# A recurrence ahead of two expert layers: where four chunks are selected, and the order of work in the ramp-up and tile 1

**Profile.** How to read it: one execution, slowest core, us unless ns; L and a number is a source line. 1 busy time by engine, 2 the same in 40 slices (tenths; PEclk the granted TensorE clock), 3 DMA queues, 4 the chain that set the end, 5 groups by cost and what they waited for, 6 DMA issues and landing times.

```text
span 887.5 us, 15988 instructions
## 1 busy us (share of the span) xinstructions
PE 871.4 (98%) x6496; PEld 712.6 (80%) x6496; DVE 608.2 (69%) x992; ACT 414.0 (47%) x737; POOL 0.8 (0%) x10
## 2 busy tenths in 40 slices
PE   8799999999999999999999999999999999999997
PEld 7678778888888888888888888888888888888886
DVE  8899887677777777855577856556565655556563
ACT  4645544344345344433455644444544544544543
POOL 0000000000000000000000000000000000000000
PEclk7999999999999999999999999999999999999999
DMA  8655233124233212301353401001001001000001
GB/s 232 190 156 161 86 118 121 42 76 145 58 104 113 77 55 64 117 1 36 130 176 105 160 1 72 37 0 72 36 1 72 36 1 72 36 0 1 36 1 38
DMA packets 32430, 67.31 MB, mean 76 GB/s; under 512 B 3296, under 2 KB 19040, under 8 KB 30816
## 3 DMA queue, kind: packets, MB, share of 16 engines
q1 hardware_dynamic: 32080, 66.18, 23.0%
q10 hardware_dynamic: 272, 0.05, 0.0%
HBM read 47.74 MB, written 18.48 MB: 75 GB/s over the span
## 4 chain that ended last, share of the span: by engine, by line
PE 89%; DVE 7%; issue 2%; ACT 2%; DMA 0%; SPq 0%; ACTq 0%; DVEq 0%
PE ps L540 41%; PE ps L503 41%; PE ps L346 2%; PE ps L435 1%; PE ps L387 1%; PE ps L420 1%; DVE w_hl L495 1%; DVE h_sb L554 1%; DVE dec_sb L295 1%; DVE g_hl L570 1%; DVE kx_sb L304 1%; DVE am_sb L360 1%; DVE dec_sb L308 1%; DVE g_sb L559 0%; DMA raw_sb<-raw 0%
## 5 line engine op out<-in xcount | busy, mean ns | idle before, releaser
L503 PE MATMUL ps<-x_hl,w_hl 128*128 128x512 f32 x1728 | 424.1, 390 | 6.4 <-ACT a_sb L550 4.9
L540 PE MATMUL ps<-g_hl,w_hl 128*128 128x512 f32 x1728 | 428.2, 392 | 0.0
L503 PEld LDWEIGHTS ps<-x_hl,w_hl 128*128 128x128 f32 x1728 | 323.7, 188 | 76.7 <-issue 4.2
L540 PEld LDWEIGHTS ps<-g_hl,w_hl 128*128 128x128 f32 x1728 | 321.2, 188 | 70.1
L566 ACT ACTIVATE g_hl<-g_sb 128x512 fp32r<-128x512 f32 x192 | 120.6, 628 | 145.7 <-DVE g_sb L559 141.4
L570 DVE TENSOR_TENSOR g_hl<-g_sb,g_hl 128x512 fp32r<-128x512 f32 x192 | 132.0, 687 | 63.6 <-ACT g_hl L566 63.6
L583 DVE TENSOR_SCALAR a_sb<-h_sb 128x512 f32<-128x512 f32 x96 | 41.0, 427 | 140.0 <-ACT h_sb L577 140.0
L577 ACT ACTIVATE h_sb<-ps,bias 128x512 f32<-128x512 f32 x96 | 66.1, 688 | 120.5 <-PE ps L503 120.5
L591 ACT ACTIVATE h_sb<-a_sb 128x512 f32<-128x512 f32 x96 | 60.7, 633 | 66.3 <-DVE a_sb L586 66.3
L550 ACT ACTIVATE a_sb<-ps,bias 128x512 f32<-128x512 f32 x96 | 65.7, 684 | 41.2 <-PE ps L503 40.7
L554 DVE SCALAR_TENSOR_TENSOR h_sb<-a_sb 128x512 f32<-128x512 f32 x96 | 65.9, 687 | 20.4 <-ACT a_sb L550 20.3
(11 more groups left out here) (70 smaller groups left out, 302.9 us busy)
## 6 DMA issues: line engine op xcount, KB each, us to landing
w_raw<-w SPq DMA_DIRECT2D x32, 384.0 KB, 3.3
raw_sb<-raw SPq DMA_DIRECT2D x22, 448.0 KB, 4.7
x_dram<-o_hl SPq DMA_DIRECT2D x6, 1536.0 KB, 5.2
x_hl<-x_dram SPq DMA_DIRECT2D x6, 1536.0 KB, 6.8
raw_sb<-raw SPq DMA_DIRECT2D x22, 228.4 KB, 3.4
v_sb<-v_in SPq DMA_DIRECT2D x24, 192.0 KB, 3.1
out<-o_hl SPq DMA_DIRECT2D x18, 256.0 KB, 2.1
x_dram<-y_sb SPq DMA_DIRECT2D x44, 96.0 KB, 2.1
```

The costliest lines, as they stand in the source:

```text
L503: mm = pe.matmul(ps[:, bank, :], w_hl[:, j, a, k * P:(k + 1) * P], x_hl[:, slot, c, k, :], start=k == 0 and i == 0, stop=k == KT - 1 and i ...
L540: mm = pe.matmul(ps[:, O_BANK + k, :], w_hl[:, j, a, DM + k * P:DM + (k + 1) * P], g_hl[:, m % 3, c, :], start=j == 0 and i == 0, stop=j = ...
```

**Timings so far.**

| | us |
|---|---|
| median of 3 runs | 889.64 (889.34 to 889.67) |
| the profiled execution | 889.36, span 887.5 |
| mean granted TensorE clock | 0.992 |
| TensorE busy | 871.4 (98%) |
| VectorE busy | 608.2 (69%) |
| ScalarE busy | 414.0 (47%) |

**Computes.**

```python
def _attn_ref(q, k, v, alpha):                       # (4, 8, 768, 48), fp32
    for t in range(S):
        state = alpha[:, :, t, :, None] * state + einsum('bhd,bhe->bhde', k[:, :, t], v[:, :, t])
        y[:, :, t] = einsum('bhd,bhde->bhe', q[:, :, t], state)

def _moe_ref(x, w_in, w_out):                        # x (3072, 384), w_in (384, 2048)
    h = x @ w_in
    g = where(h >= 1, h, where(h <= -1, 0, (h + 1) ** 2 / 4))
    return g @ w_out

def _moe2_ref(x, w_in, w_out):
    h = x @ w_in
    return (h * cos(h)) @ w_out

x = y.transpose(0, 2, 1, 3).reshape(B * S, H * D)
return _moe2_ref(_moe_ref(x, ...), ...)
```

**Patch.** Chunks 0 and 1 are now laid out on TensorE too, as chunks 2 and 3 were, and the first pair's stores and load through DRAM are gone; the thirds stand between the matmuls of the following chunks. With that, y of chunks 2 and 3 lies in `y_sb`, and the buffer that the pair's load used is free earlier. Two filler matmuls stand behind the first scores and in chunk 0. Loads of the ramp-up are issued after earlier loads have landed. On VectorE the low parts of chunks 2 and 3 come ahead of the state decay, and the scan for chunk 5 moves from before the first gate into step 0. In tile 0's 16 steps (m < 16) ScalarE runs the guards first, then the copy of g, then kt and y.

```diff
 WARM_UP = 21
-FILL = 0
+FILL = 2
 BOUND = 1e20
...
 STEP_MASK = {s + 2: g for g, s in STARTS.items()}
-PREP_X = {s - (2 if g <= EASY + 1 else 3): g for g, s in STARTS.items() if g > FIRST + 1}
+PREP_X = {max(s - (2 if g <= EASY + 1 else 3), 0): g for g, s in STARTS.items() if g > FIRST}
 PREP_P = {s - (1 if g <= EASY + 1 else 2): g for g, s in STARTS.items() if g > FIRST}
...
-        y_late = g_sb[0:ROWS, :, :].rearrange("r c (p j t) -> r c p j t", p=PAIRS, j=2)
-
-        def y_of(g):
-            return (y_late if PICKED <= g < FIRST else y_sb)[:, :, :, g % 2, :]
...
         def x_landed(s, ht):
-            return 16 * (ht + 1 if s is rep or ht == 0 else ht)
-
-        def sp_load_raw(sp, g):
-            if g >= FIRST:
+            return 16 * (ht + 1 if s is rep else ht - 1)
+
+        def sp_load_raw(sp, g, part=None):
+            if g >= FIRST and part != 1:
                 sp.wait_ge(sem["qi"], raw_gone(g) + 1)
                 sp.wait_ge(sem["gd"], GUARDS * (raw_gone(g) + 1))
-            sp.dma_start(raw_d(g), raw[g, :, 0:D_COLS]).then_inc(raw_landed("la", g)[0], 16)
-            sp.dma_start(raw_kq(g), raw[g, :, D_COLS:]).then_inc(raw_landed("lb", g)[0], 16)
+            if part != 1:
+                sp.dma_start(raw_d(g), raw[g, :, 0:D_COLS]).then_inc(raw_landed("la", g)[0], 16)
+            if part != 0:
+                sp.dma_start(raw_kq(g), raw[g, :, D_COLS:]).then_inc(raw_landed("lb", g)[0], 16)
...
             sp.wait_ge(s["x1st"], stored)
-            if ht >= 1:
+            if ht >= (1 if s is rep else 3):
                 sp.wait_ge(s["xlo"], x_split(s, ht - 1))
...
         def picked(g):
-            return ps[:, O_BANK + g - PICKED, 0:DM].rearrange("q (k c t) -> q k c t", k=KT, c=2)
+            return ps[:, O_BANK + g % 2, 0:DM].rearrange("q (k c t) -> q k c t", k=KT, c=2)
...
             pe.wait_ge(sem["pick_set"], 2)
+            if g >= 2:
+                pe.wait_ge(sem["xlo"], g - 1)
             for k in tiles:
...
                     col = 96 + P * k - 96 * p
-                    i = pe.matmul(picked(g)[:, k, :, :], pick_sb[:, col:col + P], y_of(g)[:, :, p, :],
+                    i = pe.matmul(picked(g)[:, k, :, :], pick_sb[:, col:col + P], y_sb[:, :, p, g % 2, :],
                                   start=k == 0 and p == 0, stop=p == KT)
...
         def act_pick_hi(act, g):
-            act.wait_ge(sem["pick"], g - PICKED + 1)
+            act.wait_ge(sem["pick"], g + 1)
             act.activation(chunk_of(x_hl[:, 0, 0, :, :], g), picked(g), ACT.Copy).then_inc(sem["xhi"], 1)
...
         def dve_pick_lo(dve, g):
-            dve.wait_ge(sem["xhi"], g)
+            dve.wait_ge(sem["xhi"], g + 1)
             dve.tensor_tensor(chunk_of(x_hl[:, 0, 1, :, :], g), picked(g), chunk_of(x_hl[:, 0, 0, :, :].bitcast(F32), g),
...
         def side(g, h, c):
-            return h if PICKED <= g < FIRST else h ^ c
+            return h if g < FIRST else h ^ c
...
             act.wait_ge(sem["y"], g + 1)
-            if g >= FIRST and g % 2 == 0:
-                act.wait_ge(sem["x1st"], 64 * (g // 2 - 1))
-            act.activation(y_of(g), y_banks, ACT.Copy, accum_out=g_part[:, 0, g:g + 1])\
+            if 2 <= g < FIRST + 2:
+                act.wait_ge(sem["pick"], g - 1)
+            elif g >= FIRST + 2 and g % 2 == 0:
+                act.wait_ge(sem["x1st"], 64 * (g // 2 - 2))
+            act.activation(y_sb[:, :, :, g % 2, :], y_banks, ACT.Copy, accum_out=g_part[:, 0, g:g + 1])\
                 .then_inc(sem["ye"], 1)
...
                     act_w_hi(act, s, FT + m - (STEPS - FT + 3))
+                if later is not None and m < FT:
+                    later(act, m)
+                if m < FT:
+                    act_g_hi(act, s, m)
                 if urgent is not None:
                     urgent(act, m)
-                act_g_hi(act, s, m)
+                if m >= FT:
+                    act_g_hi(act, s, m)
                 if m in SPLIT_X:
                     act_x_hi(act, s, SPLIT_X[m])
-                if later is not None:
+                if later is not None and m >= FT:
                     later(act, m)
...
             sp_load_v(sp, 1)
-            sp_load_raw(sp, 2)
-            sp_load_raw(sp, 3)
+            sp.wait_ge(*raw_landed("lb", 1))
+            sp_load_raw(sp, 2, part=0)
+            sp.wait_ge(sem["lv0"], 16)
+            sp_load_raw(sp, 2, part=1)
+            sp.wait_ge(*raw_landed("la", 2))
+            sp_load_raw(sp, 3, part=0)
+            sp.wait_ge(*raw_landed("lb", 2))
+            sp_load_raw(sp, 3, part=1)
+            sp.wait_ge(*raw_landed("la", 3))
+            sp_load_v(sp, 2)
+            sp.wait_ge(*raw_landed("lb", 3))
             sp_load_w(sp, sem, 0)
-            sp_load_v(sp, 2)
-            sp_load_raw(sp, 4)
+            sp.wait_ge(sem["lv0"], 32)
+            sp_load_raw(sp, 4, part=0)
+            sp.wait_ge(sem["wld0"], 16)
+            sp_load_raw(sp, 4, part=1)
             sp_load_v(sp, 3)
+            sp.wait_ge(*raw_landed("lb", 4))
             sp_load_w(sp, sem, 1)
+            sp.wait_ge(sem["lv1"], 32)
             sp_load_w(sp, sem, 2)
-            for c in range(2):
-                store_y(sp, 0, c)
-            sp_load_x(sp, sem, 0, 64)
-            sp_load_raw(sp, 5)
+            sp.wait_ge(sem["wld1"], 16)
+            sp_load_raw(sp, 5, part=0)
+            sp.wait_ge(sem["wld2"], 16)
+            sp_load_raw(sp, 5, part=1)
             sp_load_v(sp, 4)
...
                         store_y(sp, ht, c)
-                    sp_load_x(sp, sem, ht, 64 * ht)
+                    sp_load_x(sp, sem, ht, 64 * (ht - 1))
                 if m in SLOT_A and SLOT_A[m] + 2 < CHUNKS:
...
         def act_later(act, m):
-            if m in PREP_X:
+            if m in PREP_X and PREP_X[m] > FIRST + 1:
                 act_guard(act, PREP_X[m], 0)
...
                         act_guard(act, g + 1, i)
+                    if g >= 1:
+                        act_pick_hi(act, g - 1)
                 if g == FIRST - 2:
...
                     act_w_hi(act, sem, 1)
-                    for i in range(GUARDS):
-                        act_guard(act, FIRST, i)
+                    act_guard(act, FIRST, 0)
                 act_y(act, g)
-            act_x_hi(act, sem, 0)
             act_pick_hi(act, 2)
...
             act_pick_hi(act, 3)
+            act_guard(act, FIRST, 1)
             for i in range(GUARDS):
...
                     dve_prep_x(dve, g + 2)
+                    if g >= 1:
+                        dve_pick_lo(dve, g - 1)
             dve_state_decay(dve, FIRST - 1, 1)
...
             dve_prep_p(dve, FIRST)
+            dve_pick_lo(dve, 2)
+            dve_pick_lo(dve, 3)
+            w_lo(dve, sem, 1)
             dve_state_decay(dve, FIRST, 0)
-            dve_x_lo(dve, sem, 0)
-            dve_pick_lo(dve, 2)
-            w_lo(dve, sem, 1)
-            dve_pick_lo(dve, 3)
             w_lo(dve, sem, 2)
-            dve_prep_x(dve, FIRST + 1)
             dve_mlp(dve, sem, dve_urgent, dve_later, dve_judge, dve_flag)
...
             pe_scores(pe, 0)
+            pe_busy(pe, FILL)
             for g in range(FIRST - 1):
-                pe_busy(pe, FILL)
                 pe_kv(pe, g)
                 pe_av(pe, g)
-                pe_busy(pe, FILL)
+                if g >= 1:
+                    pe_pick(pe, g - 1, (2,))
+                else:
+                    pe_busy(pe, FILL)
                 pe_kv1(pe, g)
...
                 pe_scores(pe, g + 1)
-            pe_pick(pe, 2, (0,))
+                pe_pick(pe, g, (0, 1) if g < FIRST - 2 else (0,))
             pe_kv(pe, 3)
...
             pe_kv1(pe, 3)
-            pe_busy(pe, FILL, H_BANK)
             pe_mlp(pe, sem, pe_slots, pe_flag)
```

More of the change, by code:

```diff
@@ L31 @@
 FIRST = TT // CHUNK
-PICKED = 2
 HTS = CHUNKS // 2
@@ L183, in x_split @@
         def x_split(s, ht):
-            return ht + 1 if s is rep or ht == 0 else ht + 2
+            return ht + 1 if s is rep else FIRST + ht - 1
         def x_landed(s, ht):
-            return 16 * (ht + 1 if s is rep or ht == 0 else ht)
-        def sp_load_raw(sp, g):
-            if g >= FIRST:
+            return 16 * (ht + 1 if s is rep else ht - 1)
+        def sp_load_raw(sp, g, part=None):
+            if g >= FIRST and part != 1:
                 sp.wait_ge(sem["qi"], raw_gone(g) + 1)
                 sp.wait_ge(sem["gd"], GUARDS * (raw_gone(g) + 1))
-            sp.dma_start(raw_d(g), raw[g, :, 0:D_COLS]).then_inc(raw_landed("la", g)[0], 16)
-            sp.dma_start(raw_kq(g), raw[g, :, D_COLS:]).then_inc(raw_landed("lb", g)[0], 16)
+            if part != 1:
+                sp.dma_start(raw_d(g), raw[g, :, 0:D_COLS]).then_inc(raw_landed("la", g)[0], 16)
+            if part != 0:
+                sp.dma_start(raw_kq(g), raw[g, :, D_COLS:]).then_inc(raw_landed("lb", g)[0], 16)
         def sp_load_v(sp, g):
```

**Outcome.** New time over old: 0.9952, so close to no change.

| | before | after |
|---|---|---|
| median | 889.64 us | 885.00 us (884.07 to 887.39) |
| ratio to before | | 0.9952, 95% interval 0.9937 to 0.9968 |
| profiled execution, span | 887.5 us | 882.7 us |
| TensorE busy | 871.4 us | 871.3 us |

The kernel is faster by 0.5%, about 4.3 us by the ratio. TensorE's busy time is the same: what left are gaps (16.1 us of the span before, 11.4 after) and, of the busy time, work at half clock, in whose place came the matmuls of the selections.

What follows compares the result with a forecast made beforehand. Small TensorE matmuls at 0.53 clock were to bound 12 to 26 us, VectorE 34 to 50, TensorE nearly full later. Ramp-up +1, first gate -1.2, copy of g -2.5 gave -2.7 us: 887.0 us, range 883.5 to 890.8.

Steps and rivals of the forecast that it cites:

- The copy of g and a_sb: ScalarE's copy of g no longer queues behind kt and guards; TensorE's 4.2 and VectorE's 2.6 us waits halve, gaining 2.5 us.
- The early first gate: Low part of x and decay scan leave the path before the first gate, nearly 3 us earlier; about 1.2 us stays.
- The ramp-up: Selecting chunks 0 and 1 on TensorE costs net +1 us: +1.6 at full clock, +3.5 at the clock before.
- the step to the clock: In the ramp-up, the fuller TensorE stream may keep the clock up, taking up to 4 us off the selections' cost.
- chained loads: Loads chained behind landings may arrive late; named within the slower case of about 891.5 us, with no size of its own.
- The strongest way to the other side: Clock stays low, selections lengthen chunks' chains 3.5 to 5 us, loads arrive late; early gate given back, about 891.5 us.

**Why the prediction was right, and where its terms were off.**

**The main cause.** ScalarE's order in tile 0 is the main cause of the 4.3 us. (a_sb is ScalarE's copy of a hidden block out of the matmul's result bank; TensorE needs it before it can write the next block there.) In the new order ScalarE copies g ahead of kt and y and runs the guards in idle time. Put alone into the kernel before, it gave 0.9959 of the time (3.6 us); undone in the changed kernel it cost 3.0 us. Before, ScalarE idled for the mask ahead of kt, with the copy of g, a guard and a_sb queued behind (2.78 us at 57 us). Four waits of TensorE for a_sb between 59 and 123 us, 2.6 us together, are gone with the new order. The stretch from the last state matmul of the ramp-up to one VectorE instruction near 137 us fell from 106.12 to 102.26 us by this order alone and to 101.61 with all of the change. With all of the change but this order it was 105.59.

**The second part.** The selections and the spaced loads were put in together, and together they bring about 1 us or nothing: with ScalarE's old order the rest of the change stood at 0.9992 of the time before (0.9972 to 1.0012). Behind that stand two larger sizes that nearly cancel. With the loads issued in the old order the whole change is worth nothing (ratio 1.0000 against 0.9952, 888.98 us against 885.00), so the spaced loads are worth some 4 us, or 3 us if each median is set against the one measured beside it. Since ScalarE's order is in that kernel too, the selections in the old queue cost 3.6 us by the ratios (1.0000 against 0.9959) and 2.4 us by the medians of the same session (888.98 against 886.63). These are differences of ratios whose intervals are 0.2% wide on either side; no kernel had the selections without the new orders, and none had the spaced loads without the selections. By these numbers that last kernel could be faster than the changed one, which is not shown.

**The copy of g and a_sb.** The prediction let the waits halve and took 2.5 us. The mechanism was right and this term was too small: 3.6 us measured. TensorE's waits for a_sb in tile 0 were 4.94 us before, 1.8 us with ScalarE's order alone and 2.1 us in the changed kernel. The four behind 55 us went altogether, and two of them (0.73 us) lay behind the 100 us that the prediction counted; the one at 44.04 us (2.33 us) only moved and became shorter (1.81 us), in the changed kernel two of 0.87 and 1.26 us. These waits make up 3.1 of the 3.9 us by which the stretch fell; for the rest no run shows a cause.

**The early first gate.** The prediction took 1.2 us for low parts and a scan that no longer stand ahead of the first gate. The gate did come 2.8 us earlier (37.58 instead of 40.34 us), and TensorE's wait of 1.28 us at 37.52 us for a low part of x is gone. But VectorE is busy from there on, and the second gate came 1.0 us earlier (44.94 instead of 45.91 us). Moving the scan back changed nothing (885.19 us), and moving it in addition to ScalarE's order gained nothing (886.64 against 886.63 us). In both pairs the stretch behind the ramp-up is longer with the scan in step 0 (101.61 against 100.96 us, 103.18 against 102.26), so its move is, if anything, a small loss. What stays of this term is 0.5 to 0.7 us at most: the stretch behind the ramp-up was 105.59 us instead of 106.12 with all but ScalarE's order, and 101.61 instead of 102.26 with it. That this comes from the low parts is argued from the wait that is gone and not isolated.

**The ramp-up.** The prediction took +1 us as the net cost of the selections: 1.6 us at a full clock, 3.5 at the old one, less up to 4 if the fuller stream holds the clock. The sum was near (0.9992 of the time for all but ScalarE's order; the last state matmul at 33.70 us instead of 33.86), but the step to the clock failed, so that it came near is partly luck. The fuller stream does not hold the clock: with all selections and fillers in place and the loads issued at once, the clock was 0.50 from 18 to 24 us. With the loads spaced it was 1.00 from 8 to 30 us in all four kernels, also in the one without the fillers. The selections themselves took 3.6 us at a full clock and not 2.9. The prediction called chained loads a risk of arriving late; the one new wait for a load in the first 100 us is one of ScalarE of 0.3 us, and the spacing was the thing that paid. The strongest way to the other side, 891.5 us with a low clock and late loads, lay 2.5 us over what the kernel takes with the loads issued at once (888.98 us); there the clock was low, but no engine waited for a load between 10 and 34 us.

**What the spacing does.** In the four kernels with the loads in the old order, TensorE stops at the same place of its program, after about 220 matmul records, with nothing to wait for: 0.79, 0.98, 2.49 and 1.92 us. The DMA share is 1.04 from 12 to 16 us. The one packet of the "instruction" queue of that time starts between 13.7 and 14.6 us; in the four kernels with spaced loads it starts between 11.5 and 11.9 us, and there is no gap at record 220. Rows of that queue, the kernel before from 14 to 16 us:

```profile
q1 hardware_dynamic: 346, 0.67, 105.4%
q8 instruction: 1, 0.02, 3.2%
```

and the kernel after from 10 to 12 us:

```profile
q1 hardware_dynamic: 173, 0.52, 80.6%
q8 instruction: 1, 0.02, 3.4%
```

This fits a block of TensorE's program that stands behind the 3.5 MB of loads issued in the first 6 us. The Trainium skill, "Runtime: NRT & Kernel Launch", section "Instruction fetch mechanics", says that an engine's program is streamed in blocks of 16 KiB, 256 instructions, over a DMA queue of its own, and that crossing into the next block is mostly hidden. The trace agrees on the size: the page of the kernel after has

```profile
q8 instruction: 53, 0.87, 0.4%
```

0.87 MB in 53 packets, 16.4 KB each, and the gaps stand at about 220, 471 and 597 records, 126 or about twice that apart (a record is a matmul and its weight load, so 252 instructions and a few waits; 6528 records are 52 such blocks). It does not agree on "hidden": the gaps were 0.45 to 2.5 us. The packets' own times say more. In all ten gaps of the eight traces TensorE goes on 1.37 to 1.67 us after the packet that belongs to the place has landed:

| kernel | records before | gap, us | packet landed | TensorE goes on |
|---|---|---|---|---|
| before | 221 | 0.79 | 15.20 | 16.79 |
| before + ScalarE's order + scan moved | 221 | 0.98 | 14.75 | 16.33 |
| before + ScalarE's order | 221 | 2.49 | 15.64 | 17.31 |
| after, loads in the old order | 220 | 1.92 | 15.60 | 17.19 |
| after | 471 | 1.27 | 24.27 | 25.79 |
| after | 597 | 1.06 | 29.67 | 31.12 |
| after, ScalarE's old order | 471 | 0.45 | 23.53 | 24.90 |
| after, ScalarE's old order | 597 | 1.34 | 29.09 | 30.51 |
| after, scan before the first gate | 471 | 1.01 | 24.12 | 25.57 |
| after, scan before the first gate | 597 | 1.61 | 29.99 | 31.45 |

At record 220 of the four kernels with spaced loads TensorE came 2.2 to 2.7 us after the landing and did not stop. So the late packet as the cause of the gap rests on ten gaps that agree and on one run, in which issuing the loads at once moved the packet from 11.5 to 14.6 us and brought the gap back; no run moved the packet alone.

**How the clock follows.** In the two kernels with the longest gaps the clock fell right behind them: 0.70 and then 0.50 after 1.92 us, and 0.52 in the 2 us from 18 us after 2.49 us. After a gap of 0.98 us it fell as well, to 0.50 from 18 to 20 us. With spaced loads it fell in two of the four kernels, behind the gap at record 597: to 0.50 at 32 us after 1.34 us, and to 0.63 at 32 us after 1.61 us. But gaps of 1.27, 1.06 and 1.01 us left it at 1.00, and in the kernel before it fell at 12 to 14 us ahead of its gap. So a gap alone does not decide it. The Trainium skill, "TensorE: Matmul & The Clock Gate", section "What's actually happening", has the clock set by how busy the engine has lately been; the runs agree in direction. Over all executions the mean clock was 0.993 to 0.994 in the four kernels with the old queue and 0.997 to 0.999 in the four with spaced loads. What this is worth is an estimate: a mean clock lower by 0.005 is 8.9 us of 885 at half clock, which costs at most 4.4 us, and less where small matmuls wait for other engines. The traces show 2.4 us, from the last state matmul at 33.70 us with spaced loads to 36.13 with the loads issued at once, and this holds the gap as well as the clock.

**What to carry to other kernels.**

Put an engine's in-order list so that what another engine waits for next is not behind an item that itself waits: here ScalarE idled 2.8 us for a mask with a ready copy and a guard behind it, and moving them was worth 0.4%. Look for gaps inside a group of matmuls with no releaser while the DMA engines are full: here loads that were issued long before they were needed went with a late block of the engine's program, and issuing them behind landings held up neither TensorE nor VectorE. When a change has several parts, undo each by itself: here one part's cost of 2.4 to 3.6 us was hidden by another's gain of 3 to 4. And look at the single executions behind a ratio before you read it to the tenth of a per cent: one of 896.70 us among ten is a part of the difference between nothing left of a gain and 1.6 us.

**What the runs showed of the hardware that was not expected.**

TensorE stopped for 0.45 to 2.5 us at fixed places of its program, 126 matmul records or about twice that apart, with no wait of its own, and went on about 1.5 us after a 16 KB packet of the instruction queue had landed. With the loads of the ramp-up spaced the stop at about 220 records was gone, but those at 471 and 597 were seen in three kernels (1.27 and 1.06 us, 0.45 and 1.34, 1.01 and 1.61), with the weight loads in flight. Without the fillers, eight records fewer, no such stop was seen: there the two packets landed at 22.05 and 25.77 us, 2.2 and 3.7 us before TensorE came to these places, and the last state matmul started at 31.47 us instead of 33.70. Why these packets came earlier there is open, and over ten executions the time was the same (885.06 us).

Executions of one kernel differed by up to 1.0%, the longer ones at a lower mean clock: the changed kernel with the loads issued at once took 887.66 us at 0.997 and 896.70 us at 0.985, and the kernel before 887.9 us at 0.997 and 893.26 us at 0.987. The clock does not carry all of it: the same two kernels also took 888.5 us at 0.998 and 887.62 us at 0.992.
